# New call orders for a pipelined kernel of linear attention and two MLPs on one core

### What is the reference?

```python
# r, k, v, w: [4, 8, 768, 48], w between 0.8 and 0.95; u: [8, 48]
for t in range(768):
    cur = einsum('bhd,bhe->bhde', u * k[t], v[t])
    y[t] = einsum('bhd,bhde->bhe', r[t], state + cur)
    state = w[t][..., None] * state + einsum('bhd,bhe->bhde', k[t], v[t])
x = y as [3072, 384]
h = x @ w_in                       # [3072, 1024]
sm = exp(h - max(h)) / (sum + 1e-9)
s = h * sm
x = ((s - mean(s)) / sqrt(var(s) + 1e-6) * g_ln) @ w_out
g = relu(x @ w2_in) ** 2           # [3072, 2048]
out = g @ w2_out
```

### What does the change do?

No call is added or taken away, and no call's own code is changed: only the positions in the tables. ScalarE's and GpSimd's entries for turns 0 to 2 are set anew, while TensorE's, VectorE's and the DMA queue's entries for these turns stay as they are. For turns 3 to 6, and so for all later ones, the entries of all five tables are set anew. In the diff, cut to some of these entries, a pair is (first half, second half), `right` and `side` list the levels, and `piece` maps a weight piece to its position.

```diff
@@ SP_AT, the fourth turn (the next three are set anew too) @@
-    {"load_w": 5, "load_odd": 8, "load_k": 16, "repack": 19, "load_r": 9, "load_v": 20, "keep": {15: 2, 16: 3, 17: 4, 19: 11, 20: 12, 18: 13, 21:
-     17, 22: 18}, "load": {17: 0, 18: 1, 19: 6, 20: 7, 21: 10, 23: 14, 22: 15}, "load_w2": {16: 21}},
+    {"load_w": 13, "load_odd": 9, "load_k": 17, "repack": 19, "load_r": 4, "load_v": 20, "keep": {15: 1, 16: 3, 17: 5, 18: 8, 19: 12, 21: 14, 20:
+     15, 22: 18}, "load": {17: 0, 18: 2, 20: 6, 19: 7, 21: 10, 22: 11, 23: 16}, "load_w2": {16: 21}},
...
@@ PE_AT, the fourth turn (the next three are set anew too) @@
-    {"level": ((4, 3), (10, 9), (13, 12), (15, 14), (21, 23), (24, 25)), "bonus": (7, 8), "k_natural": 31, "output": 34, "state": 38,
-     "read_state": 33, "hidden1": ((1, 5), (17, 20)), "ln": (35, 39), "narrow": (26, 22, 36), "up": (2, 6, 11, 18, 27, 30, 37, 40), "down": (0, 16,
-     19, 28, 29, 32, 41, 42)},
+    {"level": ((4, 7), (8, 9), (12, 15), (14, 16), (23, 22), (24, 26)), "bonus": (10, 5), "k_natural": 32, "output": 35, "state": 38,
+     "read_state": 34, "hidden1": ((0, 3), (18, 19)), "ln": (36, 39), "narrow": (30, 13, 25), "up": (2, 6, 11, 20, 27, 31, 37, 40), "down": (1, 17,
+     21, 28, 29, 33, 41, 42)},
...
@@ ACT_AT, the first three turns @@
 ACT_AT = [
-    {"repack": 28, "side": ((0, 2), (7, 11), (14, 18)), "right": ((1, 6), (5, 9), (10, 12), (13, 15), (16, 17)), "place": (19, 21), "level5": (20,
-     22), "k_natural": 24, "output": 27, "x_high": 29, "piece": {0: 3, 1: 4, 2: 8, 3: 23, 4: 25, 5: 26}},
-    {"repack": 32, "side": ((0, 1), (12, 13), (15, 22)), "right": ((3, 4), (7, 6), (9, 8), (14, 10), (18, 19)), "place": (20, 24), "level5": (21,
-     25), "k_natural": 27, "output": 29, "x_high": 34, "exp": (11, 16), "squares": (17, 23), "ln_high": (26, 28), "narrow": (31, 35, 36), "y_high":
-     37, "piece": {6: 2, 7: 5, 8: 30, 9: 33}},
-    {"side": ((0, 5), (14, 20), (23, 29)), "right": ((3, 4), (9, 7), (15, 12), (18, 21), (22, 27)), "place": (28, 33), "level5": (31, 34),
-     "k_natural": 36, "output": 39, "x_high": 42, "exp": (10, 24), "squares": (16, 32), "ln_high": (35, 40), "narrow": (41, 43, 45), "relu": (1, 8,
-     13, 17, 25, 30, 38, 44), "y_high": 46, "piece": {10: 2, 11: 6, 12: 11, 13: 19, 14: 26, 15: 37}},
...
+    {"repack": 28, "side": ((3, 0), (7, 10), (14, 17)), "right": ((1, 6), (5, 9), (8, 12), (13, 15), (16, 18)), "place": (19, 21), "level5": (22,
+     23), "k_natural": 25, "output": 27, "x_high": 29, "piece": {0: 2, 1: 4, 2: 11, 3: 20, 4: 24, 5: 26}},
+    {"repack": 31, "side": ((2, 0), (8, 15), (14, 19)), "right": ((3, 5), (7, 6), (10, 9), (13, 11), (18, 20)), "place": (21, 24), "level5": (22,
+     25), "k_natural": 26, "output": 30, "x_high": 34, "exp": (12, 16), "squares": (17, 23), "ln_high": (27, 28), "narrow": (32, 35, 36), "y_high":
+     37, "piece": {6: 1, 7: 4, 8: 29, 9: 33}},
+    {"side": ((4, 0), (20, 19), (23, 29)), "right": ((2, 3), (9, 6), (14, 11), (17, 21), (22, 27)), "place": (28, 32), "level5": (31, 34),
+     "k_natural": 36, "output": 39, "x_high": 42, "exp": (10, 25), "squares": (16, 33), "ln_high": (35, 40), "narrow": (41, 44, 45), "relu": (1, 8,
+     13, 15, 26, 30, 38, 43), "y_high": 46, "piece": {10: 5, 11: 7, 12: 12, 13: 18, 14: 24, 15: 37}},
...
@@ POOL_AT, the first three turns @@
 POOL_AT = [
-    {"carry": ((0, 3), (2, 4), (5, 6), (7, 9), (8, 10), (11, 13)), "masks": 1, "decay": 12, "clear": 14},
-    {"carry": ((0, 1), (4, 2), (5, 3), (6, 7), (8, 9), (13, 12)), "root": (10, 14), "decay": 11, "clear": 15},
-    {"carry": ((0, 1), (3, 2), (4, 5), (6, 9), (8, 10), (11, 12)), "root": (7, 13), "decay": 14, "clear": 15},
...
+    {"carry": ((1, 4), (3, 5), (7, 6), (8, 10), (9, 11), (12, 13)), "masks": 2, "decay": 0, "clear": 14},
+    {"carry": ((0, 1), (2, 5), (3, 6), (4, 8), (7, 10), (9, 12)), "root": (11, 13), "decay": 14, "clear": 15},
+    {"carry": ((1, 0), (2, 3), (5, 4), (6, 8), (7, 9), (12, 10)), "root": (11, 13), "decay": 14, "clear": 15},
...
```

More of the change, by code:

```diff
@@ L54 @@
      "load": {11: 1, 12: 3, 13: 6, 14: 8, 16: 10, 15: 11}},
-    {"load_w": 5, "load_odd": 8, "load_k": 16, "repack": 19, "load_r": 9, "load_v": 20, "keep": {15: 2, 16: 3, 17: 4, 19: 11, 20: 12, 18: 13, 21:
-     17, 22: 18}, "load": {17: 0, 18: 1, 19: 6, 20: 7, 21: 10, 23: 14, 22: 15}, "load_w2": {16: 21}},
[L57 to L62, removed]
+    {"load_w": 13, "load_odd": 9, "load_k": 17, "repack": 19, "load_r": 4, "load_v": 20, "keep": {15: 1, 16: 3, 17: 5, 18: 8, 19: 12, 21: 14, 20:
+     15, 22: 18}, "load": {17: 0, 18: 2, 20: 6, 19: 7, 21: 10, 22: 11, 23: 16}, "load_w2": {16: 21}},
+    {"load_w": 13, "load_odd": 15, "load_k": 12, "repack": 10, "load_r": 3, "load_v": 11, "keep": {23: 1}, "load_w2": {17: 0, 18: 2, 19: 4, 20: 5,
+     21: 6, 22: 7, 24: 8, 23: 9, 25: 14, 26: 16}},
+    {"load_w": 3, "load_odd": 6, "load_k": 4, "repack": 10, "load_r": 8, "load_v": 12, "store": 11, "load_w2": {3: 0, 5: 1, 4: 2, 6: 5, 7: 7, 8:
+     9, 9: 13, 10: 14}},
+    {"load_w": 12, "load_odd": 10, "load_k": 6, "repack": 7, "load_r": 5, "load_v": 9, "load_w2": {11: 0, 12: 1, 13: 2, 14: 3, 15: 4, 16: 8, 17:
+     11, 18: 13}},
 ]
@@ L70 @@
      13, 19, 26, 30, 33, 42)},
-    {"level": ((4, 3), (10, 9), (13, 12), (15, 14), (21, 23), (24, 25)), "bonus": (7, 8), "k_natural": 31, "output": 34, "state": 38,
-     "read_state": 33, "hidden1": ((1, 5), (17, 20)), "ln": (35, 39), "narrow": (26, 22, 36), "up": (2, 6, 11, 18, 27, 30, 37, 40), "down": (0, 16,
-     19, 28, 29, 32, 41, 42)},
-    {"level": ((2, 4), (7, 6), (15, 14), (16, 17), (21, 22), (23, 24)), "bonus": (3, 5), "k_natural": 31, "output": 35, "state": 38, "read_state":
-     34, "hidden1": ((9, 10), (18, 19)), "ln": (30, 36), "narrow": (39, 40, 41), "up": (0, 8, 13, 20, 25, 28, 33, 37), "down": (1, 11, 12, 26, 27,
-     29, 32, 42)},
@@ new lines @@
+    {"level": ((6, 3), (7, 5), (14, 15), (16, 17), (21, 22), (24, 23)), "bonus": (4, 2), "k_natural": 31, "output": 35, "state": 38, "read_state":
+     34, "hidden1": ((9, 10), (18, 19)), "ln": (30, 36), "narrow": (39, 40, 41), "up": (0, 8, 11, 20, 25, 28, 32, 37), "down": (1, 12, 13, 26, 27,
+     29, 33, 42)},
+    {"level": ((3, 2), (5, 12), (14, 19), (18, 20), (25, 26), (27, 28)), "bonus": (4, 10), "k_natural": 34, "output": 38, "state": 41,
+     "read_state": 36, "hidden1": ((0, 9), (21, 22)), "ln": (29, 37), "narrow": (13, 7, 11), "up": (1, 8, 15, 23, 30, 32, 35, 39), "down": (6, 16,
+     17, 24, 31, 33, 40, 42)},
@@ L83 @@
+    {"level": ((1, 0), (6, 7), (12, 11), (14, 13), (22, 21), (24, 23)), "bonus": (4, 5), "k_natural": 30, "output": 34, "state": 39, "read_state":
+     32, "hidden1": ((3, 8), (17, 18)), "ln": (29, 33), "narrow": (36, 40, 41), "up": (2, 9, 15, 19, 25, 28, 35, 38), "down": (10, 16, 20, 26, 27,
+     31, 37, 42)},
 ]
@@ L92 @@
      "ln_low": (43, 47), "square": (7, 12, 18, 21, 37, 39, 48, 51), "y_low": 52, "piece": {10: 6, 11: 13, 12: 17, 13: 29, 14: 35, 15: 45}},
-    {"bonus": (3, 0), "carry": ((5, 2), (8, 7), (12, 11), (23, 18), (29, 30), (38, 32)), "w_products": 4, "scores": ((14, 13), (16, 15), (21, 20),
-     (27, 26), (34, 35)), "output": 45, "state": 49, "x_low": 51, "max": (9, 37), "gate": (19, 42), "variance": (33, 44), "normalise": (39, 47),
-     "ln_low": (46, 52), "square": (17, 24, 28, 31, 40, 48, 50, 53), "piece": {16: 1, 17: 6, 18: 10, 19: 22, 20: 25, 21: 36, 22: 41, 23: 43}},
@@ L96 @@
[L96 to L101, removed]
@@ L102 @@
-    {"bonus": (0, 1), "carry": ((2, 3), (10, 7), (12, 11), (20, 16), (24, 22), (33, 26)), "w_products": 4, "scores": ((5, 6), (9, 8), (17, 15),
-     (18, 23), (30, 29)), "output": 40, "state": 44, "x_low": 43, "max": (14, 27), "gate": (19, 34), "variance": (28, 36), "normalise": (32, 37),
-     "ln_low": (38, 41), "square": (13, 21, 25, 31, 35, 39, 42, 45), "y_low": 46},
+    {"bonus": (3, 0), "carry": ((5, 2), (8, 7), (12, 10), (18, 20), (25, 27), (40, 39)), "w_products": 4, "scores": ((14, 13), (16, 15), (21, 23),
+     (30, 29), (32, 33)), "output": 46, "state": 49, "x_low": 52, "max": (9, 31), "gate": (19, 37), "variance": (36, 42), "normalise": (43, 45),
+     "ln_low": (47, 51), "square": (17, 26, 28, 35, 38, 48, 50, 53), "piece": {16: 1, 17: 6, 18: 11, 19: 22, 20: 24, 21: 34, 22: 41, 23: 44}},
@@ new lines @@
+    {"bonus": (1, 0), "carry": ((3, 2), (10, 5), (13, 12), (20, 15), (23, 18), (36, 31)), "w_products": 4, "scores": ((6, 8), (9, 16), (19, 22),
+     (24, 25), (28, 29)), "output": 40, "state": 44, "x_low": 45, "max": (14, 26), "gate": (17, 34), "variance": (21, 37), "normalise": (32, 38),
+     "ln_low": (39, 41), "square": (7, 11, 27, 30, 33, 35, 42, 43), "y_low": 46},
+    {"bonus": (0, 2), "carry": ((1, 3), (5, 9), (13, 15), (18, 19), (24, 23), (38, 33)), "w_products": 4, "scores": ((6, 14), (8, 16), (20, 21),
+     (29, 25), (31, 35)), "output": 42, "state": 44, "x_low": 46, "max": (11, 27), "gate": (17, 30), "variance": (26, 34), "normalise": (28, 37),
```

(32 more changed lines are left out.)

### Where does the old version spend its time?

One profiled execution on the slowest core, in us unless ns is written; L12 is line 12 of the kernel. 1 busy time (PEld: TensorE's weight loads), 2 busy tenths in 40 slices (PEclk: granted clock), 3 DMA queues, 4 the chain that ended last, 5 costly groups with the idle time before them and its releaser, 6 DMA issues.

```text
span 786.9 us, 25069 instructions
## 1 busy us (share of the span) xinstructions
PE 741.9 (94%) x10264; PEld 617.6 (78%) x10264; DVE 504.0 (64%) x1075; ACT 444.3 (56%) x952; POOL 164.4 (21%) x242
## 2 busy tenths in 40 slices
PE   2659989899999999999999999999999999999997
PEld 2548789678988888888888888878888888887886
DVE  6795886868748767546868546868635864623333
ACT  5786785776835757625756724766633673422322
POOL 5342140341303313111313111322101300000000
PEclk9988999999999999999999999999999999999999
DMA  6605718757443744343545342444532433424652
GB/s 177 220 23 189 267 71 291 249 180 252 173 164 108 238 154 150 120 159 109 202 140 183 136 160 102 146 174 151 169 143 87 158 126 128 159 81 152 205 194 90
DMA packets 34017, 125.49 MB, mean 159 GB/s; under 512 B 5104, under 2 KB 10608, under 8 KB 33904
## 3 DMA queue, kind: packets, MB, share of 16 engines
q1 hardware_dynamic: 33264, 123.13, 45.6%
q10 hardware_dynamic: 640, 0.75, 0.3%
HBM read 105.39 MB, written 17.30 MB: 156 GB/s over the span
## 4 chain that ended last, share of the span: by engine, by line
PE 86%; ACT 4%; issue 3%; DVE 3%; DMA 2%; SPq 1%; POOL 0%; DVEq 0%; ACTq 0%; POOLq 0%
PE hid L674 25%; PE acc L691 25%; PE flex L624 12%; PE flex L655 12%; PE flex L552 4%; PE flex L638 3%; PE flex L592 2%; PE flex L579 2%; ACT att L1064 1%; ACT r_right L1064 1%; PE flex L567 1%; PE flex L603 1%; PE flex L527 1%; PE flex L556 1%; DMA r_right<-in_rO 1%
## 5 line engine op out<-in xcount | busy, mean ns | idle before, releaser
L674 PE MATMUL hid<-y_hi,w 128*128 128x512 f32 (+1 forms) x624 | 202.2, 382 | 0.8 <-ACT y_hi L1064 0.5
L691 PE MATMUL acc<-g_hi,w 128*128 128x512 f32 (+1 forms) x624 | 197.4, 377 | 1.6 <-DVE g_lo L936 1.0
L1300 POOL TENSOR_TENSOR k_t<-k_t,w_up 128x256 f32<-128x256 f32 x120 | 91.3, 778 | 224.0 <-PE flex L552 176.6
L674 PEld LDWEIGHTS hid<-y_hi,w 128*128 128x128 f32 x624 | 115.6, 189 | 23.3 <-issue 1.6
L691 PEld LDWEIGHTS acc<-g_hi,w 128*128 128x128 f32 x624 | 114.9, 188 | 23.5 <-issue 1.6
L932 DVE TENSOR_TENSOR act<-act 128x512 f32<-128x512 f32 (+1 forms) x104 | 75.0, 721 | 83.2 <-ACT g_hi L1064 83.0
L1064 ACT ACTIVATE act<-hid 128x512 f32<-128x512 f32 (+1 forms) x104 | 59.0, 567 | 122.1 <-PE hid L674 115.1
L1064 ACT ACTIVATE r_right<-r_t 64x256 f32<-64x256 f32 x240 | 100.6, 419 | 44.9 <-DVE r_t L846 41.7
L674 PE MATMUL hid<-y_lo,w 128*128 128x512 f32 (+1 forms) x312 | 116.7, 374 | 0.0
L691 PE MATMUL acc<-g_lo,w 128*128 128x512 f32 (+1 forms) x312 | 116.5, 373 | 0.0
L936 DVE TENSOR_TENSOR g_lo<-act,g_hi 128x512 fp32r<-128x512 f32 (+1 forms) x104 | 75.4, 725 | 3.6
(11 more groups left out here) (114 smaller groups left out, 1083.6 us busy)
## 6 DMA issues: line engine op xcount, KB each, us to landing
w<-split_w SPq DMA_DIRECT2D x88, 768.0 KB, 4.5
split_w<-w SPq DMA_DIRECT2D x16, 768.0 KB, 5.6
r_t<-in_rT SPq DMA_DIRECT2D x11, 512.0 KB, 5.1
w_t<-in_wT SPq DMA_DIRECT2D x11, 512.0 KB, 6.1
k_t<-in_kT SPq DMA_DIRECT2D x11, 512.0 KB, 5.4
v_n<-in_vN SPq DMA_DIRECT2D x12, 384.0 KB, 4.1
out<-o_stage SPq DMA_DIRECT2D x5, 768.0 KB, 7.6
o_stage<-in_w2in SPq DMA_DIRECT2D x16, 192.0 KB, 3.8
```

Source lines behind the costliest of these rows:

```text
L674: last = mm(hid[:, cols], w2[:, step % RING, w, k * P:(k + 1) * P], y[:, k, cols], start=n == 0, stop=n == len(terms) - 1)
L691: last = mm(acc[:, d, cols], w2[:, step % RING, w, rows], gx[:, step % 2, cols], start=j == 0 and n == 0, stop=j == final and n == 2, skip ...
L1300: e.tensor_tensor(halves(k_t[K_BUF[l + 1]][:, half(h)], l)[:, :, 0, :], left, right_w, ALU.mult).then_inc(k_ready[h], 1)
```

### What were the times without the change?

| | |
|---|---|
| median of three runs | 789.54 us (789.45 to 789.89) |
| the profiled execution | 788.64 us, its span 786.9 us |
| TensorE (PE) busy | 741.9 us, 94% of the span |
| VectorE (DVE) busy | 504.0 us, 64% |
| ScalarE (ACT) busy | 444.3 us, 56% |
| GpSimd (POOL) busy | 164.4 us, 21% |
| chain that ended last | PE 86%, ACT 4%, issue 3%, DVE 3%, DMA 2% |
| granted clock of TensorE | 0.83 from 40 to 60 us, 0.92 and 0.91 in the next two 20 us, 1.00 from 100 us on |

### Did it help?

New time over old: 1.0052, so slower.

The changed kernel takes 792.86 us, the median of seven runs (790.88 to 795.35), and the kernel before, run beside it, 789.45 us (786.01 to 789.89). The ratio is 1.0052, with a 95% interval of 1.0034 to 1.0071: slower by half a per cent, some 4 us. The profiled execution took 792.94 us, its span is 791.2 us.

A forecast was written before the change was run, and what follows sets the result against it. TensorE was taken to bound the kernel from about 130 us, the filling of the pipeline before that. Idle time returned, a copy lost and a little lost later gave 789.5 - 2 + 0.4 + 0.2 = 788.1 us, range 785.6 to 791.0.

The forecast's parts named there:

- The step for the later turns: From about 130 us: TensorE bounds the kernel, new tables issue the same work; at best half a microsecond returns, nothing counted.
- The half microsecond of idle time in 120 us: In the 120 us from 440: TensorE busy for 119.45 us, the idle rest taken as the most new tables could return.
- priced at 0.2 us: Later turns: "a little lost" there, entered as + 0.2 us in the forecast sum.
- The step for the first turns: Before 130 us, where pipeline filling bounds: a new order returns some 2 us of idle time, less 0.4 us lost.
- ScalarE's own idle time: First three turns: 0.66 us for the third weight piece, 1.07 us for VectorE's r, and a few like it.
- 0.4 us for a copy: First turn: the first half's side copy stands behind a weight piece awaiting its transfer, costing one copy, about 0.4 us.
- The rival on the other side: Nine later turns: TensorE waits about 0.4 us in each, early gain fails, 793 us; chance of slower 0.22.
- the early gain: First three turns: some 2 us of idle time returned, less 0.4 us lost; the rival has it fail.

### Why was the prediction wrong?

The forecast was a gain of 1.4 us (788.1 us, range 785.6 to 791.0); measured was a loss of 0.52% (792.86 us beside 789.45).

**The main cause.** The loss has two sources. The new orders of the later turns cost 0.36% when they alone are put in (interval 0.21 to 0.52%), and the traces show TensorE running out of program there: the next block of 256 of its instructions comes late while data transfers fill the DMA engines, and where a block holds many short matmuls, TensorE stands still at its end, for 0.4 to 1.8 us in the changed kernel. From 118 us on such waits grow from 4.9 us to 7.3 us, and to 7.4 us with the new later orders alone. With the transfers of the later turns cut to 64 columns these waits shrink to at most 0.9 us, and the new later orders take 779.64 us against 779.75 us with the old ones (known to some 2 us). The new orders of ScalarE and GpSimd in the first three turns cost 0.43% alone (0.28 to 0.59%), and still 3.2 us with the transfers cut (782.92 against 779.75 us); that cost does not hang on the later transfers, and it is only in part explained.

**The step for the later turns: TensorE bounds them, the new tables issue the same work, so nothing is counted.** This step failed. The half microsecond of idle time in 120 us was read as a limit of what could be gained; that it could grow was priced at 0.2 us. In the changed kernel TensorE's idle time from 260 to 680 us is 3.17 us instead of 1.30, and the later orders alone cost 0.36%, some 2.8 us. The old orders had such gaps too: with no releaser to be seen, the kernel before loses 2.40 us at one spot, at 145.77 us. TensorE's table fixes which short matmuls fall on the end of a block, and all the tables together fix which transfer is under way just then. So the order of calls decides more than what waits behind what.

The Trainium skill, in Runtime: NRT & Kernel Launch, section Instruction fetch mechanics, says that an engine's program comes in 16 KiB blocks of 256 instructions, which its sequencer fetches through a DMA queue of its own while it executes the current one, and that the cost of crossing a block is mostly hidden. The trace agrees on the size (82 packets of 16 KB for 21,075 records of TensorE). On the cost it agrees for most of the 82 blocks only: from 118 us on five blocks of the kernel before and seven of the changed one are waited for, 4.9 and 7.3 us together.

**The step for the first turns: a new order can return ScalarE's own idle time, some 2 us, less 0.4 us for a copy.** This step failed as well; no gain was left, and the first turns' new orders cost 0.43%. The idle times were there, and one of them did go: ScalarE's 0.66 us before the third weight piece; and TensorE's waits at the tree's last level shrank in turn 1. But apart from that one copy the sum counted only what ends and not what the new order starts. In turn 0 it starts two things, which TensorE's timeline of the changed kernel shows:

```profile
12.03 0.66 PE L552 MATMUL flex<-r_right,k_t 128*32 128x32 f32 x32 [0.56 <-ACT k_t L1064]
...
22.14 0.33 PE L552 MATMUL acc<-r_right,k_t 128*32 128x32 f32 x6 [1.39 <-issue]
...
28.29 2.22 PE L567 MATMUL flex<-ident,k_t 128*128 128x128 f32 x8 [3.05 <-ACT att L1064]
```

First, the side copy behind a weight piece costs 0.56 us at 12.03 us, near the 0.4 us that I had set down. The transfer of the next weight piece waits for that very product and is issued at 12.73 instead of 11.78 us. Then a program block comes late: its packet starts 3.7 us after the block ahead is entered (1.4 to 2.6 us in the six traces with turn 0's old order), and TensorE waits 1.39 us at 22.14 us. This gap, of 0.77 to 1.39 us, stands at the same instruction in each of the five traces with turn 0's new order and in none of the six others. So it comes with the new order; why the packet starts late is open, for in the last microsecond before it starts, at 19.28 us, the DMA engines were idle:

```profile
18.00:19.00 1.00, 0.93 (x64) 0.96 (x64) 0.96 (x4) 0.96 (x3) 0.02 (x1) 1.00 0.00 0
```

GpSimd waits 2.32 us for the product behind this gap, and ScalarE's last side copy for GpSimd:

```profile
23.38 0.42 ACT L1064 ACTIVATE k_t<-k_t 128x256 f32<-128x256 f32 x1 [1.71 <-POOL k_t L1300]
```

Second, the weight piece put between the two placements, and the second placement put ahead of the first half's level 5, hold back the first half of the heads, so that both halves' transpositions run at 28.29 us; the old order had begun the first at 25.48 us, while ScalarE still placed the second half. The output product starts at 31.58 instead of 29.45 us. Turn 0's order alone measured +0.16% (-0.01 to +0.34%), so this may not be all of the first turns' 0.43%, and whether turns 1 and 2 lose a rest stays open. Single traces can't place it: with the old orders of the first turns the state product of turn 2 starts between 113.9 and 118.7 us (six traces), with the new ones between 117.1 and 117.9 us (four).

**The rival on the other side: TensorE waits 0.4 us more in each of nine later turns and the early gain fails, 793 us.** The figure was near, in part by luck. That TensorE would wait in the later turns was right, though the prediction named no cause, but the later orders alone cost some 2.8 us (0.36%), not 3.6, and the waits lie in single blocks and not in every turn. The rest came from the first turns, where the rival had only the gain failing and the runs showed a loss. The long waits of the changed kernel in the later turns name no engine. Waits for other engines' data do appear when the orders of a turn are mixed: with TensorE's new later order against the other engines' old ones the kernel took 803.70 us, and with its old one against their new ones 800.44 us.

**The range** of 5.4 us allowed for little loss: its upper end, 791.0 us, is 1.5 us above the kernel before. Runs of one and the same kernel already spread over 4 us (786.0 to 789.9 us before, 790.9 to 795.4 us after).

### What carries over to other kernels?

Where an engine is busy for 99% of a stretch, look at what the last per cent is. Here it was waits without a releaser, inside runs of very short instructions, at block distances in the instruction count: waits for the program itself, which a new order deals out anew. Before polishing the order of calls, try to keep big transfers away from long runs of short matmuls, or to put a few wide matmuls among them. Neither was tried here; what was measured is that with the transfers all but taken away TensorE's idle time from 118 to 680 us fell from 7.6 to 0.3 us in the changed kernel. When an order is changed at the start of a pipeline, follow the transfers that wait for the moved call, and not only the engine that issues it.

### What did the runs show of the hardware?

The end of a 256-instruction block was visible in TensorE's records: in the eleven traces every wait without a releaser from 100 us on ends at the same remainder (193 of 256), but for one of 0.53 us in the kernel with TensorE's new later order and the others' old ones. In the kernel before, a block's packet took some 0.9 to 1.4 us, and it started some 1.1 us after the block ahead was entered when the other queues were idle and some 3 us after it when they were full (medians). Where TensorE was waiting for it, it went on 1.2 to 1.5 us after the landing.

From these figures, as an estimate, the next block can be entered some 3.4 us after the last one with idle queues (1.1 + 1.0 + 1.3), and some 5.3 us after it with busy ones (3 + 1.0 + 1.3); where a block's own work is shorter, TensorE waits for the next. At 140.95 us of the changed kernel a block was entered with the queues full: the next packet started 3.18 us later, took 0.88 us, and TensorE went on 1.47 us after it landed, at 146.48 us: of the 5.5 us between the two entries it worked 3.7 and stood still 1.82. Full queues may not be the only reason for a late packet: ahead of the wait at 115.27 us it started 4.85 us after the entry, though the DMA engines had then been idle for a microsecond.
